# The last attention pair's softmax keeps its exponentials unscaled, and the first unit of the next layer gets another order

## The diff under test

In the last pair the scalings of the exponentials, and the per-step sum and reciprocal that they needed, are left out. Its row sums are inverted once, written to DRAM and spread over the partitions, as for the other pairs, and VectorE multiplies the two halves of that pair's output with them. For this inverse_all and v_raw change places in memory. The first unit of layer one is reordered: VectorE makes T3's second low part behind the last transposes' low parts, and T1's low parts ahead of the last pair's output; ScalarE makes T1's second high part earlier, and the second unit's raw high part and B21's second high part later; GpSimd starts the second unit's sums of weights only once T1's low parts are made; TensorE waits for the sums' low parts of the weights (g_ready) only ahead of T3, and for the raw ones ahead of B11.

```diff
@@ SyncE
             load_pair(w2_d, 0, 1)
+            write_rows(PAIRS)
+            spread_rows(PAIRS)
@@ GpSimd, pair_sums and pair
                 if isinstance(unit, int) and unit == 1:
                     pool.wait_ge(wp_done, PAIRS)
+                    pool.wait_ge(x_ready, X_LOW_ORDER.index((T1, 1)) + 1)
...
                 else:
+                    pool.wait_ge(v_ready[1], PAIRS)
                     pair_raw_low(0, 0)
@@ ScalarE
-                    if last and k in NORM_ON_ACT:
-                        act.wait_ge(rnorm_done, k + 1)
-                        act.activation(prob[k % 3][:, :], prob[k % 3][:, :], ACT.Copy,
-                                       scale=rnorm[:, k:k + 1]).then_inc(norm_done[k % UQ], 1)
...
             x_take_t2()
             kept1(0, 0, 0, u_x)
-            pair_raw_high(1, 1)
+            x_operand_high(T1, 1)
             kept1(0, 0, 1, u_x)
-            x_operand_high(T1, 1)
             attention_halves(3, PAIRS - 1, keep=False)
             kept2(0, 0, 0, u_x)
+            kept2(0, 0, 1, u_x)
+            pair_raw_high(1, 1)
             x_operand_high(B21, 0)
-            kept2(0, 0, 1, u_x)
-            x_operand_high(B21, 1)
             kept4(0, 0, 0, u_x)
             kept4(0, 0, 1, u_x)
+            x_operand_high(B21, 1)
             x_operand_high(T4, 0)
@@ VectorE
-            def sum_eps(p, k):
-                dve.wait_ge(exp_done, STEPS * p + k + 1)
-                dve.tensor_scalar(rowsum_eps[:, k:k + 1], rowsum[:, k:k + 1], 1e-9, None,
-                                  ALU.add).then_inc(eps_done, 1)
-            def inverse(p, k):
-                dve.wait_ge(eps_done, k + 1)
-                dve.reciprocal(rnorm[:, k:k + 1], rowsum_eps[:, k:k + 1]).then_inc(rnorm_done, 1)
-            def normalise(p, k):
-                dve.wait_ge(rnorm_done, k + 1)
-                dve.tensor_scalar(prob[k % 3][:, :], prob[k % 3][:, :], rnorm[:, k:k + 1], None,
-                                  ALU.mult).then_inc(norm_done[k % UQ], 1)
...
-                dve.tensor_tensor(x_f[rows, PAIRS - 1, cols], src, x_tmp[hf][rows, :], ALU.add).then_inc(x_done, 1)
+                dve.tensor_tensor(x_f[rows, PAIRS - 1, cols], src, x_tmp[hf][rows, :], ALU.add).then_inc(x_added, 1)
+
+            def attention_scale(hf):
+                cols = slice(HALF * hf, HALF * hf + HALF)
+                dve.wait_ge(x_added, 2 * PAIRS - 1 + 2 * hf)
+                dve.wait_ge(inverses_spread, 32 * PAIRS)
+                dve.tensor_tensor(x_f[:, PAIRS - 1, cols], x_f[:, PAIRS - 1, cols], inverse_all[:, cols],
+                                  ALU.mult).then_inc(x_done, 1 + hf)
...
-                    if k == QT and not last:
+                    if k == QT:
                         sums_eps_of(p, 0)
...
                     if last and k == STEPS - 1:
+                        sums_eps_of(p, 1)
+                        inverse_of(p)
+                        turn(p)
                         x_operand_low(T3, 0)
-                        x_operand_low(T3, 1)
...
             transposed_lo(PAIRS - 1, STEPS - 1)
+            x_operand_low(T3, 1)
             x_sum4_begin()
             x_operand_low(T2, 0)
             x_operand_low(T2, 1)
+            x_operand_low(T1, 0)
+            x_operand_low(T1, 1)
             dve.wait_ge(x_kept, 4 * PAIRS - 1)
             attention_out(slice(0, 2 * D), 0, x_f[:, PAIRS - 1, 0:HALF])
+            attention_scale(0)
             x_sum4(0)
-            x_operand_low(T1, 0)
-            x_operand_low(T1, 1)
             attention_out(slice(0, D), 1, x_f[0:D, PAIRS - 1, HALF:SEQ])
             dve.wait_ge(x_tmp_done, 4 * PAIRS)
             attention_out(slice(D, 2 * D), 1, pv_bank[D:2 * D, 0:HALF])
+            attention_scale(1)
             x_sum4(1)
@@ TensorE, transpose and unit
-                if last:
-                    pe.wait_ge(norm_done[k % UQ], k // UQ + 1)
-                else:
-                    pe.wait_ge(exp_done, s + 1)
+                pe.wait_ge(exp_done, s + 1)
...
-                pe.wait_ge(g_ready, 2 * pair + j + 1)
-                if operand:
-                    pe.wait_ge(g_raw_split, 2 * pair + j + 1)
+                pe.wait_ge(g_raw_split, 2 * pair + j + 1)
...
                 for go, *args in behind_first:
                     go(*args)
+                pe.wait_ge(g_ready, 2 * pair + j + 1)
```

More of the change, by code:

```diff
@@ L55 @@
 WARM = (10, 14)
-NORM_ON_ACT = (2, 3, 5, 8, 9, 11)
 A11, A12, A22, S1, S2, S3, S4 = range(7)
@@ L111, in build @@
         rowsum = at("rowsum", [128, STEPS], F32, CONST + 1216)
-        rowsum_eps = at("rowsum_eps", [128, STEPS], F32, CONST + 1280)
-        rnorm = at("rnorm", [128, STEPS], F32, CONST + 1344)
         sums_eps = at("sums_eps", [128, STEPS], F32, CONST + 1536)
@@ L132, in build @@
         qk_raw = at("qk_raw", [128, 2, SEQ], F32, a); a += 6 * KB
-        v_raw = [at(f"v_raw{j}", [128, QT, D], F32, a + j * 1536) for j in range(2)]; a += 3 * KB
         v_st = [at(f"v_st{j}", [128, QT, 2 * D], F32R, a + j * 3 * KB) for j in range(2)]; a += 6 * KB
+        inverse_all = at("inverse_all", [128, SEQ], F32, a); a += 3 * KB
         prob = [at(f"prob{j}", [128, SEQ], F32, a + j * 3 * KB) for j in range(3)]; a += 9 * KB
@@ L137, in build @@
         pt_lo = [at(f"pt_lo{j}", [128, QT, HALF], F32R, a + j * 9 * KB) for j in range(2)]; a += 18 * KB
+        v_raw = [at(f"v_raw{j}", [128, QT, D], F32, a + j * 1536) for j in range(2)]; a += 3 * KB
         codes = at("codes", [128, HALF], F32, a); a += 1536
         q_codes = at("q_codes", [128, HALF], F32, a); a += 1536
-        inverse_all = at("inverse_all", [128, SEQ], F32, a); a += 3 * KB
         x_tmp = [at(f"x_tmp{j}", [128, HALF], F32, a + j * 1536) for j in range(2)]; a += 3 * KB
@@ L240, in build @@
         s_done, max_done, escale_done, ebias_done = sem("s_done"), sem("max_done"), sem("escale_done"), sem("ebias_done")
-        exp_done, eps_done, rnorm_done = sem("exp_done"), sem("eps_done"), sem("rnorm_done")
-        norm_done = [sem(f"norm_done{j}") for j in range(UQ)]
+        exp_done = sem("exp_done")
         pad_set, sums_eps_done, inverses_done = sem("pad_set"), sem("sums_eps_done"), sem("inverses_done")
@@ L1104, in pair @@
                         row_max(*nxt)
-                    if last:
-                        sum_eps(p, k)
                     if nxt:
                         exp_scale(*nxt)
-                    if last:
-                        inverse(p, k)
                     if nxt:
                         exp_bias(*nxt)
-                    if last and k not in NORM_ON_ACT:
-                        normalise(p, k)
                     if k == 0 and not first:
@@ L1324, in scores, with transpose @@
                 mm.then_inc(s_done, 1)
-            def transpose(p, k, last):
+            def transpose(p, k):
                 s = STEPS * p + k
-                if last:
-                    pe.wait_ge(norm_done[k % UQ], k // UQ + 1)
-                else:
-                    pe.wait_ge(exp_done, s + 1)
+                pe.wait_ge(exp_done, s + 1)
                 for j in range(2):
@@ L1413, in pair @@
                         values(p, u4, part)
-                    transpose(p, k, last)
+                    transpose(p, k)
             def keep_warm(count):
```

## The computation

```python
mask = q_bucket[:, :, :, None] == k_bucket[:, :, None, :]     # buckets from the signs of q @ proj, k @ proj
scores = np.where(mask, scale * np.matmul(q, k.transpose(0, 1, 3, 2)), -1000000000.0)
scores = scores - np.max(scores, axis=-1, keepdims=True)
attn = np.exp(scores)
attn = attn / (np.sum(attn, axis=-1, keepdims=True) + 1e-09)
x = np.matmul(attn, v)                 # 2 x 8 heads, 768 x 64 -> x: 1536 x 512
h = (x @ w1) * (x @ w2)                # layer one, 512 -> 1024
x = h @ w3 @ w_out                     # 1024 -> 512
return (1.0 / (1.0 + np.exp(-(x @ w_gate))) * (x @ w_val) @ w_out2)
```

## Baseline

| what | value |
|---|---|
| time, median of 3 runs | 747.89 us (747.79 to 748.35) |
| the profiled execution: its time | 748.67 us |
| the profiled execution: its span | 746.9 us |
| TensorE (PE) busy | 726.1 us, 97% |
| VectorE (DVE) busy | 435.8 us, 58% |
| ScalarE (ACT) busy | 432.3 us, 58% |
| GpSimd (POOL) busy | 363.8 us, 49% |
| chain that ended last, by engine | PE 81%, DVE 9%, ACT 4%, issue 3% |

### Its profile

The page is one execution under the profiler, slowest core; times in us unless marked ns, Lnnn a source line. Parts: engine busy times, 40 slices in busy tenths (PEclk is TensorE's granted clock), DMA queues, the critical chain, the costliest instruction groups (busy, mean ns, idle before and its releaser), DMA issues.

```text
span 746.9 us, 12529 instructions
## 1 busy us (share of the span) xinstructions
PE 726.1 (97%) x4120; PEld 675.8 (90%) x4120; DVE 435.8 (58%) x837; ACT 432.3 (58%) x819; POOL 363.8 (49%) x308
## 2 busy tenths in 40 slices
PE   6899999999999889999999999999999999999998
PEld 4789898988989778999999999999999999988886
DVE  5879889898888989415336345541441434855100
ACT  5978888888888887463454434635336355705100
POOL 3897658375578794564358100255446534320000
PEclk9899999999999999999999999999999999999999
DMA  4665465554566100001110000001000100501001
GB/s 131 189 187 156 114 166 150 132 159 126 142 157 135 32 29 28 29 29 57 28 29 29 1 1 1 29 29 52 33 28 29 57 28 6 163 1 70 29 29 42
DMA packets 28003, 53.43 MB, mean 72 GB/s; under 512 B 4976, under 2 KB 13504, under 8 KB 27968
## 3 DMA queue, kind: packets, MB, share of 16 engines
q1 hardware_dynamic: 27664, 52.94, 25.8%
q10 hardware_dynamic: 304, 0.07, 0.0%
HBM read 32.18 MB, written 3.19 MB: 47 GB/s over the span
## 4 chain that ended last, share of the span: by engine, by line
PE 81%; DVE 9%; ACT 4%; issue 3%; DMA 1%; POOL 1%; DVEq 0%; ACTq 0%; SPq 0%
PE pair_bank L1423 14%; PE pair_bank L1425 14%; PE pair_bank L1424 14%; PE bank L1425 6%; PE bank L1424 6%; PE bank L1423 6%; PE bank L1336 6%; PE pair_bank L1321 5%; PE bank L1351 5%; DVE rowmax L1000 2%; DVE pt_lo L1048 2%; PE bank L1385 2%; PE bank L1384 2%; PE bank L1386 2%; ACT prob L727 1%
## 5 line engine op out<-in xcount | busy, mean ns | idle before, releaser
L1184 DVE TENSOR_TENSOR u<-bank,u 128x384 f32<-128x384 f32 x80 | 44.3, 555 | 136.0 <-ACT u L687 126.3
L687 ACT ACTIVATE u<-pair_bank 128x384 f32<-128x384 f32 x120 | 58.7, 491 | 107.0 <-PE pair_bank L1425 107.0
L1048 DVE TENSOR_TENSOR pt_lo<-bank,pt_hi 128x384 fp32r<-128x384 f32 x192 | 97.6, 550 | 24.2 <-ACT pt_hi L687 23.6
L727 ACT ACTIVATE prob<-pair_bank,ebias,escale 128x768 f32<-128x768 f32 x96 | 95.7, 997 | 9.3 <-DVE ebias L1011 9.3
L687 ACT ACTIVATE pt_hi<-bank 128x384 fp32r<-128x384 f32 x192 | 83.8, 488 | 29.5 <-PE bank L1336 29.0
L1321 PE MATMUL pair_bank<-mk,sq 128*128 128x384 f32 x384 | 93.0, 365 | 2.7 <-ACT prob L727 2.5
L1000 DVE TENSOR_REDUCE rowmax<-pair_bank 128x1 f32<-128x768 f32 x96 | 90.7, 945 | 2.9 <-PE pair_bank L1321 2.8
L1336 PE MATMUL bank<-ident,prob 128*128 128x128 f32 x576 | 83.2, 279 | 6.1 <-DVE pt_lo L1048 5.0
L1336 PEld LDWEIGHTS bank<-ident,prob 128*128 128x128 f32 x576 | 67.6, 142 | 22.1 <-DVE pt_lo L1048 5.8
L1423 PE MATMUL pair_bank<-y_hi,g_hi 128*128 128x384 f32 x240 | 80.2, 334 | 0.0
L549 POOL TENSOR_TENSOR g_sum<-g_raw,g_raw 128x256 f32<-128x256 f32 x20 | 18.0, 898 | 110.5 <-PE bank L1425 110.5
(11 more groups left out here) (170 smaller groups left out, 1889.6 us busy)
## 6 DMA issues: line engine op xcount, KB each, us to landing
sq<-hl SPq DMA_DIRECT2D x42, 192.0 KB
qk_raw<-in_qk SPq DMA_DIRECT2D x7, 768.0 KB, 5.7
mk<-hl SPq DMA_DIRECT2D x14, 384.0 KB
w_raw<-in_w SPq DMA_DIRECT2D x16, 256.0 KB, 2.7
v_raw<-in_v SPq DMA_DIRECT2D x16, 192.0 KB, 2.7
wo_raw<-in_wo SPq DMA_DIRECT2D x12, 256.0 KB, 3.7
out<-out_sb SPq DMA_DIRECT2D x12, 256.0 KB, 2.0
mk<-hl SPq DMA_DIRECT2D x14, 192.0 KB
```

The lines of the kernel that those rows point to most:

```text
L687: return act.activation(dst, src, ACT.Copy)
L727: act.activation(prob[k % 3][:, :].rearrange("p (c n) -> p c n", c=KC), pair_bank[k % 2][:, :, 0:HALF], ACT.Exp, bias=ebias[:, k:k + 1], s ...
L1048: dve.tensor_tensor(pt_lo[(k // UQ) % 2][cut], t_bank[j][:, 0:384].rearrange("p (t n) -> p t n", t=3), pt_hi[(k // UQ) % 2][cut].bitcast(F ...
L1184: dve.tensor_tensor(acc, src, acc, ALU.add).then_inc(done, 1)
```

## Timing with the edit

The edit hardly moved the run time (-0.42%).

| | before | after |
|---|---|---|
| median of 6 runs | 747.78 us (747.41 to 748.35) | 744.61 us (744.16 to 745.46) |
| ratio, 95% interval | | 0.9958 (0.9948 to 0.9968) |
| span of the profiled execution | 746.9 us | 743.4 us |

The kernel became 3.2 us faster, 0.42%.

What follows compares the result with a forecast made beforehand. VectorE's chain sets the last pair's pace, TensorE is nearly gapless elsewhere, so idle time removed comes off the end: 5.5 + 1.5 - 0.7 - 0.5 = 5.8, with stretched matmuls about 6.5 us. Predicted 741.4 us, range 739.4 to 744.4.

Steps and rivals of the forecast that it cites:

- the end of attention: Last pair: most of TensorE's 5.52 us of idle time goes, as VectorE and ScalarE lose scalings and small operations.
- 0.7 us that stays: Last pair: 0.5 to 1 us of TensorE's idle time remains, since ScalarE still makes three high parts in the last steps.
- The old waits of the first unit: Layer one's first unit: TensorE's waits of 0.52 us for T1's low part and 0.95 us behind ScalarE's copies should go.
- the added work on VectorE: Before B21 and T4: two added scalings, about 0.6 us each, may return about 0.5 us of the gain.
- asking for the sums later is harmless: Second unit's weights: GpSimd's last low part, ended at 300.67, is now needed two microseconds later, so a later start costs nothing.
- stretched matmuls: TensorE matmuls that ran stretched and count as busy: a little more gain, taking the sum from 5.8 to about 6.5 us.

## Looking back

### Why the prediction found the gain and missed what took half of it back

**Where the time was, and the end of attention: right.** The prediction put the gain into TensorE's idle time in the last pair, 5.5 us, less 0.7 us that stays. From the copy that opens the last pair on ScalarE to the last high parts of its transposes, the stretch went from 280.80 - 243.34 = 37.46 us to 273.70 - 242.45 = 31.25 us: 6.2 us shorter.

**The old waits of the first unit, put at 1.5 us: mostly right.** The 0.52 us for T1 went, the 0.95 us behind ScalarE's copies fell to 0.44 us.

**The step that failed: the added work on VectorE "may return about 0.5 us", and "asking for the sums later is harmless".** The prediction asked only when TensorE needs GpSimd's sums of the second unit's weights, which indeed was not at stake. It did not ask whom GpSimd would hold up, and so priced VectorE's operations in front of B21, the first block of x that needs the last pair's output, as if each ran alone. By its terms the stretch from the last high parts to the second unit's first matmul should have shrunk by 1.0 us (1.5 - 0.5). It grew from 300.73 - 280.80 = 19.93 us to 297.33 - 273.70 = 23.63 us, by 3.7 us, and by 3.4 us in a second trace.

**The main cause of the shortfall: GpSimd's work beside VectorE's.** From 283.8 to 289.6 us GpSimd's sums and the low part of those weights stood beside four VectorE operations in front of B21, and these took 0.97, 0.98, 1.09 and 2.12 us. With this work of GpSimd cut to 8 of 256 columns, and besides it only two more copies on ScalarE, they took 0.60, 0.56, 0.55 and 0.56 us. VectorE's chain from the last transposes' low parts to B21's took 9.4 us instead of 12.3 us, TensorE's wait for B21 vanished, the stretch took 20.49 us, and the kernel 742.05 us against 745.10 us for the changed kernel measured beside it: 3.05 us back. Removing the two scalings instead gave 746.50 us. Nor is the later start alone to blame: with GpSimd's sums let go about 8 us earlier the kernel took 745.94 us, and in its one trace, of its fastest execution, the chain still took 12.1 us, as other operations of it were held up.

**How it reached TensorE.** In the first trace TensorE waited 1.4 us for the last transposes' low parts, held up behind a 128x6 operation of 1.26 us and a low part of 2.17 us beside GpSimd, and 1.91 us for B21; then its clock stood at 1.2 GHz, and the twelve matmuls of B21 took 3.75 us instead of 2.08 us. In the second trace of the same kernel it waited 1.93 us for the last transposes, the clock fell right there, and the wait for B21 was 0.31 us: the time lost ahead was time it would have waited for B21 anyway. Both took the same time (745.18 and 745.10 us), and in both VectorE's chain took 12.3 us: the chain sets it, and not the place where TensorE stops. 6.2 - 3.7 = 2.5 us, and 0.9 us by which the first execution reached the last pair earlier, give nearly all of the 3.5 us between the two spans (746.9 and 743.4 us).

**What was not shown.** That the unscaled exponentials and the new order are worth less apart (745.95 us, and 749.37 us, which is slower than before) than together (744.61 us) is measured; what makes the difference is read from traces. That GpSimd's new wait is good because it keeps GpSimd out of the way of the operations on the row sums is argued: with the old order the runs split into 745.2 to 746.0 and 748.0 to 748.6 us, and with those operations behind the last transposes they lay between 745.9 and 747.0 us, with no better median. What the clock costs was read from single traces and not isolated by a run; one execution of the changed kernel at a mean granted clock of 1.000 still took 744.90 us.

Without the collision the forecast of 741.4 us would have been nearly met (742.05 us), but in part by luck, through errors that offset each other: the end of attention gained 6.2 us where the sum had 4.8 us, or 5.5 us with the 0.7 us that it added for stretched matmuls, and the stretch behind it did not shrink by 1.0 us with GpSimd's work cut either (20.49 us against 19.93 us), as the wait for the last transposes, which the sum did not have, stayed at 1.90 us. With four high parts and one low part moved, VectorE's row sums behind the last transposes, and GpSimd's sums over before the scalings, a kernel took 741.03 us.

That GpSimd's work and VectorE's hold each other up agrees with the Trainium skill, "SBUF — State Buffer", section "Who interferes with whom": a VectorE instruction with two SBUF inputs and a GpSimd instruction that reads SBUF exclude each other as a whole, as do one in a two-port mode and any GpSimd instruction, and one with a single SBUF input outside those modes does not contend. The trace agrees: 2.12 us against 0.56 us for the scaling, and 0.56 us both times for the addition that reads PSUM. The 128x6 operation has a single SBUF input and was held up all the same; whether it ran in such a mode no run shows.

### What to carry to other kernels

Where VectorE's SBUF-to-SBUF operations are on the critical path, GpSimd's work beside them is on it too, so ask of a later start not only who needs the result but whom the work will hold up. Put GpSimd's work where VectorE reads PSUM, or give part of it to ScalarE (741.03 us with both, among other moves); shifting it inside the same stretch (745.97 us later and 745.94 us earlier, against 744.61 us) only changes who pays. Do not put a tiny VectorE operation on SBUF in front of one that TensorE waits for while GpSimd runs back to back. And take a second trace before blaming a wait: here the two traces of one kernel lost the same time in different places.

### What was unexpected in the hardware

- A VectorE operation held up by GpSimd did not always get in after GpSimd's current instruction. With unscaled exponentials and the old order, one of 128x6 elements took 5.12 us, across the rest of one low part of GpSimd, all of a second and three sums. In the changed kernel the same operation got in between the two low parts in one trace (1.26 us) and only behind both in another (3.06 us). Four of the eleven runs with the old order are 2 to 3 us longer than the rest; one of these four was traced, so that the others had the same cause is an inference.
- GpSimd is held up too: a sum of 0.74 us took 1.45 us beside VectorE's low parts when the sums were moved later.
- After 1.91 us of idle TensorE ran at 1.2 GHz for over 3 us, which cost 1.67 us on twelve matmuls. After a wait of 1.93 us for the last transposes, in another execution of the same kernel, the clock fell too; after one of 1.90 us at the same place, in the kernel with GpSimd's work made small, it did not. So the length of a wait alone did not settle it.
